# Pooled and banded attention with two routed expert layers: another order of the attention's units, and exponentials that take the maximum as a bias

## The chip, the core and the metric

One NeuronCore of a Trainium2 chip runs the whole program. Its engines work side by side, each through its own queue in order, and wait for each other by semaphores: TensorE (PE) multiplies matrices into PSUM, VectorE (DVE) and ScalarE (ACT) read PSUM and SBUF, GpSimd (POOL) works in SBUF only, SyncE (SP) issues DMAs. The metric is the device time of one execution in microseconds; less is better.

## The reference, cut to what matters

The first stage is attention over q, k and v of shape (4, 8, 576, 64), in two parts that are added; two layers of routed experts follow.

```python
q_d = q.reshape(B, H, Sd, factor, D).mean(axis=3)     # k_d, v_d alike; factor 4, Sd 144
out_d = sm_attn(q_d, k_d, v_d)                        # full attention over 144 means
out_up = np.repeat(out_d, factor, axis=2)
mask = np.abs(pos[:, None] - pos[None, :]) < factor
scores = np.where(mask, scale * (q @ k.T), -1e9)      # a band of 7 keys for each query
...
return out_up + softmax(scores) @ v
...
x = moe(x, ...)     # argmax expert of 8 for each of 2304 tokens, relu(x w1) w2
return moe2(x, ...)
```

## The kernel before

The attention is cut into 34 *units*. A *pooled* unit `pBP` is two heads (pair P) of batch B in the pooled attention: scores of 144 x 144 for each head, held as 72 x (2 heads x 2 halves x 144). A *local* unit `lI` is 128 tokens in all 8 heads, with windows of 70 keys: 128 x (8 x 70). `Order` (line 66) lists the units by hand, and every engine runs through *slots* k = 0, 1, 2, ... with its own piece of the software pipeline:

- TensorE, slot k: scores of unit k, router logits of unit k-6 (local), turning (transposing) the probabilities of k-3, transposing the result rows of k-5 (local), product with v of k-4.
- DVE, slot k: maxima of unit k, row sums of k-1, adding the pooled result for k-4 (local), and the sums over 4 neighbours of q and k for the pooled unit k+2 (`pool_pair`).
- ScalarE, slot k: copy of the logits of k-6, exponentials of k-1, copy of the turned probabilities of k-3, copy of the rows of k-5, copy of the pooled result of k-4.
- POOL, slot k: subtracting the maximum for a local unit k, normalising k-1, and where `v_steps` says so one step of the sum of v over 4 neighbours for a batch.

A unit's scores lie in two of four banks of PSUM, which unit k+2 takes again, so that the scores of k wait until unit k-2 has been read (`s_read`, line 972). For a pooled unit DVE reads them twice: `dmax`, the maximum of each row (L685), then `dprob`, the scores less the maximum (L686), which goes to SBUF. ScalarE takes the exponential of it in place in one instruction (L524), DVE adds up the rows (L703; a column of 1e-9 stands at each row's end) and inverts (L704), POOL multiplies (L394).

v is added over 4 neighbours from `v4` (a part of `staged`, 72 x 2 x 4 x 512) into `v_sum`: batch 0 by DVE in slot 2 (L674 to L676), batches 1 to 3 by POOL in three steps each (L405, L408), in slots 4 to 6, 11 to 13 and 19 to 21. There is one `v4`, so the load for the next batch (L282) waits until the last step of the batch before. SP issues all loads in one order: q and k of batch 0 by pairs of heads, v4, two windows of v, q and k of batch 1 as a whole, two windows, and then what the slots ask for. `pool_pair` waits for its batch's q and k (L664).

The logits of all local units go to one bank, `ps_x`, where the rows are transposed as well, so that transposing the next rows waits for the copy of the logits (line 1046).

Behind the attention come, for each of two layers, the routing on DVE and TensorE and a loop over tiles of 128 tokens, with weights split in two parts. It starts when the last logits are copied.

Of the kernel before, what the change touches and what calls it, by code (L numbers as in the profile page):

```python
# [10 lines left out]
ALU = mybir.AluOpType  # L11
# [26 lines left out]
SP_ROWS = S + 2 * BAND  # L38
WINDOWS, OUTS = 4, 3
# [26 lines left out]
class Order:  # L66


    def __init__(self):
        names = ("p00 p01 p02 p03 l0 p10 l1 p11 l2 p12 l3 p13 l4 p20 l5 p21 l6 p22 l7 p23 l8 "  # L70
# [4 lines left out]
        self.v_steps = {}  # L75
# [13 lines left out]
def attention_moe(nc, q_cols, k_cols, v_rows, w_gates1, moe_w1, moe_w2, w_gate2, w_gate2_t, moe2_w1, moe2_w2, out):  # L89
    ctx = ExitStack()  # L90
    with ctx:
# [63 lines left out]
        kT = sb_early("kT", [P, HP, B * SP_ROWS])  # L155
# [6 lines left out]
        dprob = [sb_early(f"dprob{i}", [HALF, 2, 2, SD + 1]) for i in range(RING)]  # L162
# [68 lines left out]
        qk_first = [sem(f"qk_first{pair}") for pair in range(HP)]  # L231
        qk_in = [None] + [sem(f"qk_in{b}") for b in range(1, B)]
# [8 lines left out]


# [28 lines left out]
        def _(sp):  # L271
            def load_qk(b, pairs, done):
                for cols, dram, rows in ((kT, k_cols, SP_ROWS), (qT, q_cols, S)):
                    sp.dma_start(cols[:, pairs, b * rows:(b + 1) * rows],
                                 dram[:, pairs, b * rows:(b + 1) * rows]).then_inc(done, 16)

            def load_v4(b):
                if b:
                    sp.wait_ge(v_pooled, b)
# [12 lines left out]

            load_qk(0, slice(0, 1), qk_first[0])
            load_qk(0, slice(1, 2), qk_first[1])
            load_qk(0, slice(2, 3), qk_first[2])
            load_qk(0, slice(3, 4), qk_first[3])
            load_v4(0)
            load_windows(0)
            load_windows(1)
            load_qk(1, slice(0, HP), qk_in[1])  # L300
            load_windows(2)
            load_windows(3)
            for slot in order.slots:
                if slot == 2:
                    load_v4(1)
                    load_qk(2, slice(0, HP), qk_in[2])
                if slot in order.v_steps:
                    b, f = order.v_steps[slot]
                    if f == FACTOR - 1 and b + 1 < B:
                        load_v4(b + 1)  # L310
                        if b + 2 < B:
                            load_qk(b + 2, slice(0, HP), qk_in[b + 2])
# [39 lines left out]
        def _(pool):  # L352
# [57 lines left out]
            for k in order.slots:  # L410
# [4 lines left out]
                if k in order.v_steps:  # L415
                    sum_v(*order.v_steps[k])
# [827 lines left out]
```

## Time and profile before

| | us |
|---|---|
| median of 3 runs | 782.36 |
| lowest, highest | 780.44, 783.40 |
| the profiled execution | 783.84 |
| its span, first to last instruction | 782.1 |
| end of the attention in it (last copy of logits, L515) | 155.8 |

| engine | busy us | share |
|---|---|---|
| TensorE, matmuls | 727.1 | 93% |
| DVE | 495.5 | 63% |
| ScalarE | 332.4 | 42% |
| POOL | 190.1 | 24% |

The busy shares are means over stages that have different limits. Line numbers (L282) are those of the kernel before; times of the timeline count from the first instruction. DMAs of the attention's inputs, by size: k of a pair 291 KB, q of a pair 288 KB (a whole batch four times as much), v4 2 x 576 KB, a window of v 140 KB, of which a local unit has two.

### The profile page before, as it was taken

The page shows a single profiled execution, that of the slowest core. Times are in us where ns is not written, and L with a number is a line of the kernel's source. Part 1 is how long each engine was busy: PE and PEld are TensorE (multiplying, and loading weights), DVE is VectorE, ACT ScalarE, POOL GpSimd, SP SyncE. Part 2 cuts the span into 40 slices and gives each one's busy share as a digit, 9 for nine tenths or more (in the row PEclk, how much of TensorE's full clock was granted, in tenths as well). Part 3 has the DMA queues.
Part 4 walks back from the last instruction along what each step waited for, and adds up shares of the span by engine and source line. Part 5 has one row for each costly group of instructions (what it writes and reads, how often), then busy time and mean ns, then how long its engine had stood idle before and what let it go on. Part 6 is the DMA issues. An engine that isn't in the chain of part 4 may idle for free.

```text
span 782.1 us, 15472 instructions
## 1 busy us (share of the span) xinstructions
PE 727.1 (93%) x4867; PEld 598.7 (77%) x4868; DVE 495.5 (63%) x942; ACT 332.4 (42%) x430; POOL 190.1 (24%) x238
## 2 busy tenths in 40 slices
PE   3598999989999999999999989999999999999993
PEld 2377888877888878888778768688888888888882
DVE  8768899289669888889897857613444513646100
ACT  2245456345246444455535350124445524646221
POOL 3378567010111111211111001011222211222111
PEclk9998899889999999999999988899999999999997
DMA  9966322849617544366462602511625624461100
GB/s 252 265 193 171 98 100 87 290 142 362 234 40 221 182 147 158 137 186 229 160 230 93 202 28 61 195 42 63 230 87 205 206 86 141 170 220 40 54 27 17
DMA packets 46582, 118.26 MB, mean 151 GB/s; under 512 B 5943, under 2 KB 5943, under 8 KB 45840
## 3 DMA queue, kind: packets, MB, share of 16 engines
q1 hardware_dynamic: 35552, 88.32, 34.7%
q0 software_dynamic: 7200, 22.55, 8.4%
q10 hardware_dynamic: 3792, 6.87, 2.4%
q8 instruction: 25, 0.41, 0.2%
q14 instruction: 13, 0.11, 0.0%
HBM read 100.68 MB, written 18.09 MB: 152 GB/s over the span
## 4 chain that ended last, share of the span: by engine, by line
PE 63%; DVE 16%; issue 9%; POOL 5%; DVEq 2%; ACT 2%; DMA 2%; POOLq 0%; ACTq 0%; SPq 0%
PE psum L1160 16%; PE psum L1132 15%; PE psum L1138 8%; PE psum L1165 8%; PE psum L1147 4%; DVE w_lo L741 3%; DVE psum L899 2%; PE psum L1118 2%; DMA staged<-in_v_rows 2%; PE psum L1063 2%; PE psum L1056 2%; DVE l_now L899 1%; PE psum L1180 1%; PE psum L1015 1%; DVE hid_lo L888 1%
## 5 line engine op out<-in xcount | busy, mean ns | idle before, releaser
L741 DVE TENSOR_TENSOR w_lo<-staged,w_hi 128x1024 f32 (+1 forms) x128 | 148.0, 1219 | 25.7 <-issue 23.0
L1160 PE MATMUL psum<-w_hi,hid_hi 128*128 128x512 f32 x352 | 141.6, 402 | 4.5 <-ACT hid_hi L595 2.9
L1132 PE MATMUL psum<-w_hi,x_hi 128*128 128x512 f32 x352 | 142.9, 406 | 1.6 <-ACT x_hi L574 1.6
L888 DVE TENSOR_TENSOR hid_lo<-psum,hid_hi 128x1024 fp32r<-128x1024 f32 x44 | 53.7, 1220 | 141.2 <-ACT hid_hi L595 141.2
L1132 PE MATMUL psum<-w_lo,x_hi 128*128 128x512 f32 x352 | 140.3, 399 | 0.0
L1160 PE MATMUL psum<-w_lo,hid_hi 128*128 128x512 f32 x352 | 137.9, 392 | 0.0
L545 ACT ACTIVATE w_hi<-staged 128x1024 f32 (+1 forms) x128 | 124.7, 1048 | 4.1 <-issue 3.7
L568 ACT ACTIVATE y_sb<-psum,gate_list 128x512 f32<-128x512 f32 x44 | 30.3, 690 | 203.3 <-PE psum L1165 200.2
L899 DVE CUSTOM_DVE_ANT_0 psum<-y_sb,wg 128x512 f32<-128x512 f32 x168 | 109.8, 723 | 0.0
L1138 PE MATMUL psum<-w_hi,x_lo 128*128 128x512 f32 x352 | 90.0, 398 | 3.3 <-DVE x_lo L882 3.3
L588 ACT ACTIVATE hid<-psum 128x1024 f32<-128x1024 f32 x44 | 45.2, 1027 | 99.6 <-PE psum L1138 99.6
L1165 PE MATMUL psum<-w_hi,hid_lo 128*128 128x512 f32 x352 | 87.1, 389 | 0.0
L1138 PEld LDWEIGHTS psum<-w_hi,x_lo 128*128 128x128 f32 x352 | 65.7, 188 | 21.4 <-DVE x_lo L882 5.9
L1160 PEld LDWEIGHTS psum<-w_hi,hid_hi 128*128 128x128 f32 x352 | 66.2, 188 | 18.6 <-issue 5.6
L1132 PEld LDWEIGHTS psum<-w_hi,x_hi 128*128 128x128 f32 x352 | 66.7, 190 | 15.4 <-DVE w_lo L741 2.0
L1132 PEld LDWEIGHTS psum<-w_lo,x_hi 128*128 128x128 f32 x352 | 66.8, 190 | 14.8
L1165 PEld LDWEIGHTS psum<-w_hi,hid_lo 128*128 128x128 f32 x352 | 66.1, 188 | 13.7
L1160 PEld LDWEIGHTS psum<-w_lo,hid_hi 128*128 128x128 f32 x352 | 66.2, 188 | 13.1
L882 DVE TENSOR_TENSOR x_lo<-psum,x_hi 128x512 fp32r<-128x512 f32 x44 | 30.2, 687 | 49.1 <-ACT x_hi L574 39.8
L459 POOL DMA_INDIRECT out<-y_sb,dst_now x22 | 22.6, 1029 | 116.6 <-ACT y_sb L568 116.6
L1147 PE MATMUL psum<-ident,hid 128*128 128x128 f32 x352 | 47.3, 279 | 0.0
L442 POOL DMA_INDIRECT x_in<-x_rows,src_now x19 | 23.3, 1226 | 98.6 <-PE psum L1118 98.6
(173 smaller groups left out, 909.7 us busy)
## 6 DMA issues: line engine op xcount, KB each, us to landing
staged<-in_moe_w SPq DMA_DIRECT2D x128, 512.0 KB, 5.4
y_rows<-y_sb POOLq DMA_DIRECT2D x22, 256.0 KB, 4.6
v_win<-in_v_rows SPq DMA_DIRECT2D x36, 140.0 KB
staged<-in_v_rows SPq DMA_DIRECT2D x8, 576.0 KB
x_rows<-x_out ACTq DMA_DIRECT2D x18, 256.0 KB, 2.1
kT<-in_k_cols SPq DMA_DIRECT2D x3, 1164.0 KB, 15.4
qT<-in_q_cols SPq DMA_DIRECT2D x3, 1152.0 KB, 19.0
wg<-in_w_gate_t ACTq DMA_DIRECT2D x1, 2048.0 KB, 11.1
```

The lines of the kernel that those rows point to most:

```text
L545: a.activation(w_hi[:, bass.ds(slot + c * PIECE, PIECE)], staged[:, c * PIECE:(c + 1) * PIECE], ACT.Copy).then_inc(hi_done[half], 1)
L568: a.activation(y_sb[:, :], psum[:, 5, :], ACT.Copy, scale=gate_list[:, bass.ds(j, 1)]).then_inc(y_ev, 1)
L588: a.activation(hid[:, :].rearrange("p (c n) -> p c n", c=2), psum[:, 0:2, :], ACT.Relu).then_inc(h_ev, 1)
L741: w.tensor_tensor(w_lo[:, at], staged[:, c * PIECE:(c + 1) * PIECE], w_hi[:, at].bitcast(F32), ALU.subtract).then_inc(lo_done[half], 1)
L882: w.tensor_tensor(lo, psum[:, 4, :], hi.bitcast(F32), ALU.subtract).then_inc(x_inT_ev, 1)
L888: w.tensor_tensor(lo, psum[:, 2:4, :], hi.bitcast(F32), ALU.subtract).then_inc(hT_lo, 1)
L899: w.tensor_tensor_reduce(psum[:, 6 + e % 2, :], y_sb[:, :], wg2[:, e, :], 1.0, 0.0, ALU.mult, ALU.add, l_now[:, e:e + 1]).then_inc(l_step, 1)
L1132: m.matmul(psum[:, c, :], x_hi[:, i, :], wt[:, o:o + 512], start=(i == 0 and wt is w_hi), stop=False)
L1138: ins = m.matmul(psum[:, c, :], x_lo[:, i, :], w_hi[:, o:o + 512], start=False, stop=(i == KD - 1))
L1147: ins = m.transpose(psum[:, 2 + i // 4, (i % 4) * P:(i % 4 + 1) * P], hid[:, i * P:(i + 1) * P], ident[:, :])
L1160: m.matmul(psum[:, 5, :], hid_hi[:, i, :], wt[:, o:o + DM], start=(i == 0 and wt is w_hi), stop=False)
L1165: ins = m.matmul(psum[:, 5, :], hid_lo[:, i, :], w_hi[:, o:o + DM], start=False, stop=(i == KF - 1))
```

## The change

It has six parts.

1. Order: `l0 l1 p10 l2 p11 l3 p12 p13` stands where `l0 p10 l1 p11 l2 p12 l3 p13` stood. From l4 on the order is as before.
2. Exponentials of pooled units: DVE makes the maximum and multiplies it by minus the scale (a small operation on 72 x 4). ScalarE reads the scores from PSUM in four instructions of 72 x 144, with the maximum as bias, and gives the row sums as it goes. DVE adds 1e-9 to the sums and inverts them. The scores of unit k wait for the exponentials of k-2 where that was pooled.
3. Sums of v: in halves of 512 columns. Batch 0: one half by DVE and one by POOL, in slot 3. Batch 1: two steps in each of slots 6 to 8. Batches 2 and 3: one step in each of slots 10 to 15 and 18 to 23.
4. Loads: q and k by pairs of heads in every batch, with a semaphore for each; the first windows of v ahead of v4.
5. The logits of the last five local units go to a bank of scores that is no longer used.
6. Rows of k are padded from 582 to 592 columns a batch.

```diff
-        names = ("p00 p01 p02 p03 l0 p10 l1 p11 l2 p12 l3 p13 l4 p20 l5 p21 l6 p22 l7 p23 l8 "
+        names = ("p00 p01 p02 p03 l0 l1 p10 l2 p11 l3 p12 p13 l4 p20 l5 p21 l6 p22 l7 p23 l8 "
...
-        for b, slots in ((1, (4, 5, 6)), (2, (11, 12, 13)), (3, (19, 20, 21))):
-            for f, slot in enumerate(slots, 1):
-                self.v_steps[slot] = (b, f)
+        self.v_steps = {k: [] for k in self.slots}
+        self.v_steps[3] = [(0, 1, f) for f in range(1, FACTOR)]
+        for b, slots in ((1, (6, 6, 7, 7, 8, 8)), (2, (10, 11, 12, 13, 14, 15)), (3, (18, 19, 20, 21, 22, 23))):
+            for i, slot in enumerate(slots):
+                self.v_steps[slot].append((b, i // (FACTOR - 1), i % (FACTOR - 1) + 1))
...
+        def logits_bank(i):
+            return 2 * (i % 2) if order.place(("local", i)) + TURN + 3 >= order.n else ps_x
...
             def load_v4(b):
                 if b:
-                    sp.wait_ge(v_pooled, b)
+                    sp.wait_ge(v_pooled, 2 * b)
...
-            load_v4(0)
             load_windows(0)
+            load_v4(0)
             load_windows(1)
-            load_qk(1, slice(0, HP), qk_in[1])
+            load_qk(1, 0)
             load_windows(2)
+            for pair in range(1, HP):
+                load_qk(1, pair)
...
             def sum_v(b, c, f):
...
-                    g.tensor_tensor(total, v4[:, :, 0, :], part, ALU.add).then_inc(v_part, 1)
+                    g.tensor_tensor(total, v4[:, c, 0, :], part, ALU.add).then_inc(v_part, 1)
...
             def exps(k):
...
-                    a.activation(dprob[k % RING][:, :, :, 0:SD], dprob[k % RING][:, :, :, 0:SD], ACT.Exp,
-                                 scale=SCALE / FACTOR ** 2).then_inc(s_exp, 1)
+                    if k >= RING:
+                        act.wait_ge(bank_full, k - RING + 1)
+                    for s in range(2):
+                        for c in range(2):
+                            ins = a.activation(dprob[k % RING][:, s, c, :], pooled_scores(k)[:, s, c, :], ACT.Exp,
+                                               scale=SCALE / FACTOR ** 2, bias=dmax[:, k % RING, s, c:c + 1],
+                                               accum_out=dsum[:, k % RING, s, c:c + 1])
+                    ins.then_inc(s_exp, 1)
...
             def maxima(k):
...
                     chain.link(w.tensor_reduce(top, banks, X_AXIS, ALU.max))
-                    w.tensor_tensor(dprob[k % RING][:, :, :, 0:SD], banks,
-                                    top.unsqueeze(3).to_broadcast([HALF, 2, 2, SD]), ALU.subtract).then_inc(s_read, 1)
+                    w.tensor_scalar(top, top, -SCALE / FACTOR ** 2, None, ALU.mult).then_inc(s_read, 1)
...
                 if order.unit(k, "pooled"):
-                    total, full = dsum[:, k % RING, :, :], dprob[k % RING][:, :, :, :]
+                    total = dsum[:, k % RING, :, :]
+                    chain.link(w.tensor_scalar(total, total, EPS, None, ALU.add))
...
-                if k == 2:
+                if k == 3:
                     sum_first_v()
...
             def scores(k):
                 if k >= 2:
-                    pe.wait_ge(s_read, k - 1)
+                    pe.wait_ge(s_exp if order.unit(k - 2, "pooled") else s_read, k - 1)
...
-                if i:
+                if i and logits_bank(i - 1) == ps_x:
                     pe.wait_ge(l_copy, i)
```

How the instructions stand, at the places that the prediction speaks of. POOL in the head, from its first normalising of a pooled unit (dprob) on; a shift by the maximum reads row_max, a normalising reads dsum or row_sum, and v_sum is the sum of v. Before:

```order
L394 TENSOR_TENSOR dprob<-dprob,dsum 72x4x144 x3
L383 TENSOR_TENSOR prob<-prob,row_max 128x8x70
L394 TENSOR_TENSOR dprob<-dprob,dsum 72x4x144
L405 TENSOR_TENSOR v_sum<-staged 72x1024
L390 TENSOR_TENSOR prob<-prob,row_sum 128x8x70
L408 TENSOR_TENSOR v_sum<-v_sum,staged 72x1024
L383 TENSOR_TENSOR prob<-prob,row_max 128x8x70
L394 TENSOR_TENSOR dprob<-dprob,dsum 72x4x144
L408 TENSOR_TENSOR v_sum<-v_sum,staged 72x1024
```

After:

```order
L395 TENSOR_TENSOR dprob<-dprob,dsum 72x576 x3
L406 TENSOR_TENSOR v_sum<-staged 72x512
L409 TENSOR_TENSOR v_sum<-v_sum,staged 72x512 x2
L384 TENSOR_TENSOR prob<-prob,row_max 128x8x70
L395 TENSOR_TENSOR dprob<-dprob,dsum 72x576
L384 TENSOR_TENSOR prob<-prob,row_max 128x8x70
L391 TENSOR_TENSOR prob<-prob,row_sum 128x8x70 x2
L406 TENSOR_TENSOR v_sum<-staged 72x512
L409 TENSOR_TENSOR v_sum<-v_sum,staged 72x512
L384 TENSOR_TENSOR prob<-prob,row_max 128x8x70
L395 TENSOR_TENSOR dprob<-dprob,dsum 72x576
L409 TENSOR_TENSOR v_sum<-v_sum,staged 72x512
```

Batch 1's sum, which stood right behind the first shift of a local unit, now stands behind the shifts and normalisings of two local units; half of batch 0's sum is new on POOL.

ScalarE in the middle, where pooled and local units alternate (logits are the copy of the router's logits, dprob a pooled exponential, prob a local one, turned the copy of turned probabilities). Before:

```order
L515 ACTIVATE logits<-psum 128x16
L524 ACTIVATE dprob<-dprob 72x4x144
L496 ACTIVATE turned<-psum 72x576
L521 ACTIVATE prob<-prob 128x8x70
L493 ACTIVATE turned<-psum 70x1024
L509 ACTIVATE x_out<-psum 128x512
```

After:

```order
L516 ACTIVATE logits<-psum 128x16
L529 ACTIVATE dprob,dsum<-psum,dmax 72x144 x4
L497 ACTIVATE turned<-psum 72x576
L522 ACTIVATE prob<-prob 128x8x70
L494 ACTIVATE turned<-psum 70x1024
L510 ACTIVATE x_out<-psum 128x512
```

The order is the same, but four instructions that read PSUM and dmax stand for one that worked in SBUF.

SP at the start, from the loads of batch 0's v on. Before:

```order
L282 DMA staged<-in_v_rows 72x2048 x2
L291 DMA v_win<-in_v_rows 70x512 x4
L274 DMA kT<-in_k_cols 128x4x582
L274 DMA qT<-in_q_cols 128x4x576
L291 DMA v_win<-in_v_rows 70x512 x4
L282 DMA staged<-in_v_rows 72x2048 x2
```

After:

```order
L287 DMA staged<-in_v_rows 72x2048 x2
L296 DMA v_win<-in_v_rows 70x512 x2
L279 DMA kT<-in_k_cols 128x592
L279 DMA qT<-in_q_cols 128x576
L296 DMA v_win<-in_v_rows 70x512 x2
L279 DMA kT<-in_k_cols 128x592
L279 DMA qT<-in_q_cols 128x576
```

Batch 1's q and k come pair by pair, the first of them ahead of the third window.

## Rows read from the trace of the kernel before

**Rows 1.** Groups of instructions, 0 to 260 us: busy us, mean ns | idle before.
```profile
L408 POOL TENSOR_TENSOR v_sum<-v_sum,staged 72x1024 f32<-72x1024 f32 x6 | 14.1, 2355 | 0.0
...
L686 DVE TENSOR_TENSOR dprob<-psum,dmax 72x576 f32<-72x576 f32 x16 | 12.1, 753 | 0.5
L703 DVE TENSOR_REDUCE dsum<-dprob 72x4 f32<-72x580 f32 x16 | 11.9, 746 | 1.2 <-ACT dprob L524 1.1
...
L524 ACT ACTIVATE dprob<-dprob 72x576 f32<-72x576 f32 x16 | 10.8, 675 | 16.8 <-DVE dprob L686 16.8
...
L509 ACT ACTIVATE x_out<-psum 128x512 f32<-128x512 f32 x18 | 10.5, 585 | 2.6 <-PE psum L1048 2.6
...
L496 ACT ACTIVATE turned<-psum 72x576 f32<-72x576 f32 x16 | 10.2, 638 | 2.6 <-PE psum L1009 2.6
...
L899 DVE DVE_READ_ACCUMULATOR2_ANT l_now<- 128x1 f32 x40 | 5.5, 138 | 0.0
...
L502 ACT ACTIVATE d_out<-psum 128x144 f32<-128x144 f32 x16 | 4.6, 288 | 5.6 <-ACT x_out L509 4.0 <-PE psum L1028 1.6
...
L568 ACT ACTIVATE y_sb<-psum,gate_list 128x512 f32<-128x512 f32 x6 | 4.1, 688 | 25.4 <-PE psum L1165 25.4
...
L704 DVE RECIPROCAL dsum<-dsum 72x4 f32<-72x4 f32 x16 | 2.8, 174 | 0.5
```

**Rows 2.** Timeline, head of the attention: start, duration, instruction [idle before, releaser].
```profile
21.65 0.71 SPq L282 DMA_DIRECT2D staged<-in_v_rows  x2
...
21.77 1.23 PE L1028 MATMUL psum<-turned,v_sum 72*64 72x144 f32 x8 [1.19 <-DVE v_sum L676]
...
26.99 0.75 DVE L664 TENSOR_REDUCE k_pool<-kT 128x144 f32<-128x576 f32 x1 [3.04 <-DMA qT<-in_q_cols]
...
36.31 2.34 POOL L405 TENSOR_TENSOR v_sum<-staged 72x1024 f32<-72x1024 f32 x1 [4.18 <-DMA staged<-in_v_rows]
...
63.04 1.11 POOL L383 TENSOR_TENSOR prob<-prob,row_max 128x560 f32<-128x560 f32 x1
```

**Rows 3.** Stretches: length, busy us (count) by engine, granted clock, DMA share, GB/s.
```profile
60.00:72.00 12.00, 11.40 (x204) 9.80 (x207) 11.44 (x20) 5.22 (x11) 12.00 (x8) 1.00 0.51 145
72.00:84.00 12.00, 10.14 (x104) 8.39 (x93) 8.87 (x15) 5.92 (x10) 5.67 (x6) 0.58 0.67 167
100.00:120.00 20.00, 18.68 (x319) 15.45 (x320) 18.96 (x33) 11.26 (x21) 12.57 (x11) 1.00 0.29 99
```

**Rows 4.** Timeline of TensorE, products with v of local units, and one wait.
```profile
45.95 1.98 PE L1038 MATMUL psum<-turned,v_win 70*64 70x64 f32 x32
...
55.28 1.15 PE L1038 MATMUL psum<-turned,v_win 70*64 70x64 f32 x32
...
61.24 1.15 PE L1038 MATMUL psum<-turned,v_win 70*64 70x64 f32 x32
...
67.88 1.15 PE L1038 MATMUL psum<-turned,v_win 70*64 70x64 f32 x32
...
74.26 1.89 PE L1056 MATMUL psum<-wg,xT 128*128 128x16 f32 x8 [1.86 <-ACT x_out L509]
...
86.21 1.15 PE L1038 MATMUL psum<-turned,v_win 70*64 70x64 f32 x32
...
123.08 1.15 PE L1038 MATMUL psum<-turned,v_win 70*64 70x64 f32 x32
```

**Rows 5.** Timeline of ScalarE and TensorE around one pooled exponential.
```profile
60.83 0.18 ACT L515 ACTIVATE logits<-psum 128x16 f32<-128x16 f32 x1 [0.50 <-PE psum L1056]
60.91 0.67 ACT L524 ACTIVATE dprob<-dprob 72x576 f32<-72x576 f32 x1
...
62.33 0.71 PE L980 MATMUL psum<-k_pool,q_pool 64*72 64x144 f32 x8
```

**Rows 6.** DMA issues from 46 to 72 us: size, median us to landing.
```profile
kT<-in_k_cols SPq DMA_DIRECT2D x1, 1164.0 KB, 11.3
```

**Rows 7.** Timeline of TensorE at the end of the attention.
```profile
151.94 1.09 PE L1048 MATMUL psum<-ident,xT 128*128 128x128 f32 x4 [0.36 <-ACT logits L515]
```

More of the change, by code:

```diff
@@ L230, in attention_moe @@
         lo_done = [sem("w1_lo_done"), sem("w2_lo_done")]
-        qk_first = [sem(f"qk_first{pair}") for pair in range(HP)]
-        qk_in = [None] + [sem(f"qk_in{b}") for b in range(1, B)]
+        qk_in = [[sem(f"qk_in{b}_{pair}") for pair in range(HP)] for b in range(B)]
         v_in = [sem(f"v_in{r}") for r in range(WINDOWS)]
@@ L271, in _, with load_qk @@
         def _(sp):
[L272 to L275, printed above, removed]
+            def load_qk(b, pair):
+                for cols, dram, rows in ((kT, k_cols, K_COLS), (qT, q_cols, S)):
+                    sp.dma_start(cols[:, pair, b * rows:(b + 1) * rows],
+                                 dram[:, pair, b * rows:(b + 1) * rows]).then_inc(qk_in[b][pair], 16)
             def load_v4(b):
                 if b:
-                    sp.wait_ge(v_pooled, b)
+                    sp.wait_ge(v_pooled, 2 * b)
                 for c in range(2):
@@ L291, in load_windows @@
                     sp.dma_start(v_win[:, i % WINDOWS, half, :], v_rows[at:at + KS, :]).then_inc(v_in[i % WINDOWS], 16)
[L293 to L296, printed above, removed]
+            for pair in range(HP):
+                load_qk(0, pair)
+            load_windows(0)
             load_v4(0)
-            load_windows(0)
             load_windows(1)
-            load_qk(1, slice(0, HP), qk_in[1])
+            load_qk(1, 0)
             load_windows(2)
+            for pair in range(1, HP):
+                load_qk(1, pair)
             load_windows(3)
             for slot in order.slots:
[L304 to L309, printed above, removed]
+                for b, c, f in order.v_steps[slot]:
+                    if c == 1 and f == FACTOR - 1 and b + 1 < B:
                         load_v4(b + 1)
-                        if b + 2 < B:
-                            load_qk(b + 2, slice(0, HP), qk_in[b + 2])
+                        for pair in range(HP if b + 2 < B else 0):
+                            load_qk(b + 2, pair)
                 if order.unit(slot - 3, "local"):
@@ L396, in normalise, with sum_v @@
                                     ALU.mult).then_inc(s_norm, 1)
-            def sum_v(b, f):
-                total, part = v_sum[:, b % 2, :, :], v4[:, :, f, :]
+            def sum_v(b, c, f):
+                total, part = v_sum[:, b % 2, c, :], v4[:, c, f, :]
                 if f == 1:
@@ L414, in _ @@
                     normalise(k - 1)
-                if k in order.v_steps:
-                    sum_v(*order.v_steps[k])
+                for step in order.v_steps[k]:
+                    sum_v(*step)
             for layer in range(2):
@@ L662, in pool_pair @@
                 at = b % 2 * SD
-                dve.wait_ge(qk_first[pair] if b == 0 else qk_in[b], 32)
+                dve.wait_ge(qk_in[b][pair], 32)
                 w.tensor_reduce(k_pool[:, pair, at:at + SD],
-                                kT[:, pair, b * SP_ROWS + BAND:b * SP_ROWS + BAND + S].rearrange("p (j f) -> p j f", f=FACTOR),
+                                kT[:, pair, b * K_COLS + BAND:b * K_COLS + BAND + S].rearrange("p (j f) -> p j f", f=FACTOR),
                                 X_AXIS, ALU.add).then_inc(pooled, 1)
@@ L984, in scores @@
                 i = order.units[k][1]
-                for got in qk_first if i == 0 else ():
+                for got in qk_in[((i + 1) * P - 1) // S]:
                     pe.wait_ge(got, 32)
-                last = ((i + 1) * P - 1) // S
-                if last:
-                    pe.wait_ge(qk_in[last], 32)
                 banks = local_scores(k)
@@ L1054, in gate_logits @@
                 pe.wait_ge(x_copy, i + 1)
+                if logits_bank(i) != ps_x:
+                    pe.wait_ge(s_read, order.n)
+                    pe.wait_ge(l_copy, i - 1)
                 for pair in range(HP):
-                    ins = m.matmul(psum[:, ps_x, 0:2 * E], xT[i % 3][:, pair, :], wg1[:, pair, :],
+                    ins = m.matmul(psum[:, logits_bank(i), 0:2 * E], xT[i % 3][:, pair, :], wg1[:, pair, :],
                                    start=(pair == 0), stop=(pair == HP - 1))
```

35 lines of the change are left out of this document (17 added, 18 removed).

## The prediction

> **What bounds the kernel now.** I read the busy shares of the page first: TensorE is busy nearly everywhere, but that says little, so I went to the stages. The change touches only the attention, which ends when the last router logits are copied at about 156 us of the 782.1; behind it everything starts from that end, and its instructions stay as they are. So the question is how much earlier the attention ends. I then read the timeline of this part, the busy times by line [rows 1] and by stretch [rows 3], and the chain of waits.
>
> Three stages have three limits. Call a slot one step of the software pipeline, and a pair one pooled plus one local unit.
>
> *The head, to about 55 us*, is set by loads and by POOL. The first sum of v lets TensorE go on only at 21.77; DVE stands 3.04 us until all of batch 1's q and k is there, at 26.99; POOL stands 4.18 us for batch 1's v, which was issued at 21.65 and comes at 36.31. Then it adds v in three pieces of 2.35 us between its other work [rows 1, 2]. The columns call the clock full in this stretch, but matmuls of the same line take 1.98 us for 32 at 45.95 and 1.15 us from 55.28 on [rows 4]: up to there they ran at the lower level, 1.2 GHz.
>
> *The middle, 55 to 123 us*: from the local unit l1 to l11, 67.8 us [rows 4]. At full clock, with nothing to wait for, TensorE needs 5.96 us for a pair (55.28 to 61.24). The stretch holds nine pairs and one local unit alone. For the latter I allow 3.5 us, as a local unit has most of a pair's matmuls; so TensorE's own need is 9 x 5.96 + 3.5 = 57.1 us, and 10.7 us are lost. Two pairs, 67.88 to 86.21, took 18.33 us at a granted clock of 0.58 [rows 3, 4]; the seven others took (67.8 - 18.33 - 3.5) / 7 = 6.6 us each, so that 5.1 us are lost to the clock, after TensorE had stood for 1.86 us before 74.26. The other 5.6 us are DVE's and POOL's: DVE is busy 18.96 of 20 us from 100 to 120, and POOL 12.00 of 12 us from 60 to 72 [rows 3].
>
> *The end, 123 to 156 us*, is TensorE at its own pace, then a few turns of TensorE and ScalarE.
>
> **The change part by part.**
>
> *DVE.* Each of the 16 pooled units loses a subtraction of 753 ns and a row sum of 746 ns. It gains two operations on 72x4, for which I take the reciprocal's row of 174 ns, so 1.50 - 0.35 = 1.15 us less [rows 1]. At 6.6 us a pair DVE was as good as full; at 5.45 it no longer sets the pace.
>
> *ScalarE.* One exponential of 675 ns becomes four of 72x144 from PSUM, each with a pointer bias and a row sum. The nearest row is the copy of 144 columns from PSUM, 288 ns. A pointer adds what y_sb's 688 has over x_out's 585: 0.10 us. Neighbours overlap by some 0.09 us (at 60.83 a copy of 0.18 starts, and the next instruction starts 0.08 later). That makes about 0.30 us each, and 1.3 us for four, if the sum is free. If each also costs an accumulator read like DVE's, 138 ns, it is 1.85 us, and without overlap as well 2.1 [rows 1, 5]. I take 1.6, between the first two, and keep 1.3 to 2.1. So ScalarE is 0.9 us longer in each pooled unit. It has the time: its pair is some 4.0 us of work in 6, and 4.9 after.
>
> *The new wait.* The scores of unit k now wait for the exponentials of k-2, where they waited for DVE's subtraction. The exponential can start behind the logits copy, at 60.91; TensorE's next pooled scores, which take the same banks, start at 62.33 [rows 5]. There is room for 62.33 - 60.91 = 1.4 us. With 1.6 us TensorE stands 0.2 us in every pair, with 1.3 not at all, with 2.1 for 0.7 us. Behind the scores wait the turning of the next probabilities and all else on TensorE; behind the longer exponentials on ScalarE waits the copy of turned probabilities, which TensorE wants 0.65 us later, so that it adds nothing up to about 1.6.
>
> The Trainium skill has a rule against this part. "VectorE: DVE Perf Modes", section on the TRN2 errata, says that every instruction pays a fixed latency, so that many small tiles cost more than one large, and asks for 512 elements or more. The copies from PSUM agree in kind: 288 ns for 144 columns, 638 for four times as many [rows 1]. By its table ScalarE from PSUM needs 172 cycles plus the columns, an estimate of 0.26 us each and 1.05 us for four; TensorE would then never wait. That is taken up below as a rival.
>
> *The order and the sums of v.* The 18 local and 16 pooled units are the same; l1 comes before p10, and p12 and p13 stand together. Batch 1's v is wanted two slots later (6 to 8 instead of 4 to 6), in halves. Its load is issued when the first sum is done, now split between DVE and POOL: POOL's three half pieces end at some 22 us against 21.65, and the load may come at the same 36.3 us, since the bytes ahead of it are the same. But by then POOL has done the work of two more slots. With q and k by pairs DVE doesn't wait: pair 0 of batch 1 has 4.6 MB in front of and in it, against 6.3 MB that landed by 26.99, so it comes at about 20 us, and is wanted at about 21. Following the queues with the durations of these rows: TensorE begins slot 5 at some 23.6 us, where it now waits beyond 26.99; POOL stands from 31 to 36.3, then adds, and is through with batch 1 at about 46, as before, but with slot 8 instead of slot 6. TensorE, still at the lower clock, comes to the scores of l4 at about 56 instead of 59.1, and 1.4 us further in other work. That is 4.5 us. If the clock rises earlier, because TensorE then works from 22 us on without standing for loads, it is up to 8. I take 5. Below, it is 2 if the load of batch 2's v is late: issued at about 45.5 and wanted at 50, while the load of k right behind it before took 11.3 us [rows 6]. POOL would start l4's shift at 60.6 and not at 57, against 63.04 before [rows 2].
>
> *POOL in the middle.* One half piece in each of twelve slots instead of six whole ones. A half piece is at most half of 2.355 us [rows 1], so POOL needs per pair three operations of 1.12 and two of 1.18, 5.7 us, just under TensorE's. Its lumps, which held up a shift and through it ScalarE, are gone.
>
> *Middle, summed.* Nine pairs of 5.96 + 0.2 and 3.5 are 58.9 us against 67.8: 8.9 us, of which 5.1 are the dip of the clock, which I expect not to recur, since TensorE's idle pieces of 0.2 us are no longer than those from 100 to 120, where it was busy 18.68 of 20 us and the clock stayed at 1.00 [rows 3].
>
> *Tail.* The last five logits get a bank of their own; transposing the next rows waits no longer for their copy. Those waits were 0.36 us twice (the second in [rows 7]), half of which may come back in the wait for x_out: 0.4 us. Nothing else: four memsets less, and k rows 1.7% longer, are under 0.1.
>
> **Sum:** 5 + 8.9 + 0.4 = 14.3 us. Some of this will meet a wait that I haven't seen; for that I give back 1.5. The profiled execution took 783.84 us (span 782.1), so 771.0. That execution is 1.5 us above the median of 782.36, inside its own spread, so I leave the number there.
>
> **The rivals.**
> - *A second dip (20%).* The lower clock comes back somewhere in the middle, as at 72 us. It costs the same 5.1 us: 776.1.
> - *Free sums (12%).* Four exponentials fit in 1.4 us and the clock rises early in the head. 0.2 x 9 = 1.8 us and 3 us more: about 766. The copy of 288 ns speaks for the first half. The table of the page above, that of "VectorE: DVE Perf Modes" in the Trainium skill, would give this case too.
> - *The loads still set the head (10%).* The order then doesn't do what it is for: v of batch 1 later than 36.3 or v of batch 2 at 57, head gain 2 instead of 5, and ScalarE at 1.85 us makes TensorE stand 0.45 us a pair, 2.2 us more than summed; with a dip as well, 771 + 3 + 2.2 + 5.1 = 781.3: no change.
> - *ScalarE becomes the bound (8%), slower.* Four exponentials with their reads at 2.1 us or above: TensorE stands 0.7 us in each pair, 4.5 us more than summed (0.5 us over nine pairs); it would then stand a tenth of the time, against 1.32 of 20 us from 100 to 120, where the clock held, so that it falls twice, 10.2 us; and head gain only 2. 771 + 4.5 + 10.2 + 3 = 789. It decides from an exponential group of about 1.9 us on, and only with the clock; against it speaks the 288 ns.
>
> **How the numbers follow.** My forecast has 50%, 767 to 775. Range: 763, below the free sums, to 780, above a second dip; it leaves out the last two rivals. A measurement of this kernel tells 0.5%, 3.9 us, from no change: faster is below 778.4. Faster: 50 + 12 and most of the second dip, 76%. Same 15%, slower 9%.
>
> **What would show it.** In the changed profile: (1) rows of an exponential of 72x144 near 0.4 us, with or without a row for an accumulator read; from the first to the last of four 1.6 us. (2) TensorE's scores waiting for ScalarE, 0.2 us a pair. (3) No DVE wait for q or k near 27 us, the POOL wait for v near 31 to 36 with l1 already normalised, l4's shift at 57. (4) From l1's to l11's product with v 59 to 61 us, clock 1.00 throughout. (5) DVE's busy share from 60 to 120 down by a sixth. (6) The last logits copied at 142 to 144 us, and everything behind shifted by the same. I am wrong if the clock falls in the middle, if the copies of turned probabilities are late behind the exponentials, or if POOL stands for batch 2's v for more than 4 us.

## The result, and the profile after

| | before | after |
|---|---|---|
| median (runs) | 782.11 (4) | 776.48 (4) |
| lowest, highest | 780.44, 783.40 | 775.01, 776.76 |
| the profiled execution | 783.84 | 776.74 |
| its span | 782.1 | 775.1 |
| last router logits copied, end of the attention | 155.8 | 151.3 |

The ratio is 0.9933, with a 95% interval of [0.9909, 0.9956]: 5.6 us faster, where the forecast of 771.0 is 11.1 us below the same median. The sign was right and the time is inside the range of 763 to 780, but half of the gain is missing. It lies within 0.4 us of what the first rival gave, "a second dip": 776.1. The ratios here and below compare fast executions alone, while a median can include one in a slower state of the chip (779.06 of v_by_half, 777.73 of half_old_head).

The timeline of TensorE, products with v of some local units, in the profile after (start, duration, instruction [idle before, releaser]). They answer to [rows 4]; l1, l3, l4, l5, l9, l10, l11, l12 in this order:

```profile
42.95 1.23 PE L1041 MATMUL psum<-turned,v_win 70*64 70x64 f32 x32
...
59.11 1.15 PE L1041 MATMUL psum<-turned,v_win 70*64 70x64 f32 x32
...
74.50 1.98 PE L1041 MATMUL psum<-turned,v_win 70*64 70x64 f32 x32
83.61 1.15 PE L1041 MATMUL psum<-turned,v_win 70*64 70x64 f32 x32
...
106.44 1.15 PE L1041 MATMUL psum<-turned,v_win 70*64 70x64 f32 x32
113.46 1.15 PE L1041 MATMUL psum<-turned,v_win 70*64 70x64 f32 x32
119.95 1.15 PE L1041 MATMUL psum<-turned,v_win 70*64 70x64 f32 x32
126.09 1.15 PE L1041 MATMUL psum<-turned,v_win 70*64 70x64 f32 x32
```

The same 32 matmuls take 1.98 us at 74.50 and 1.15 us elsewhere: the lower level of the clock is back in the middle. By stretch, after (length, busy us (count) of PE, PEld, DVE, ACT and POOL, granted clock, DMA share, GB/s), to be read beside [rows 3]:

```profile
40.00:52.00 12.00, 10.54 (x109) 8.50 (x100) 9.79 (x17) 6.58 (x17) 10.43 (x9) 0.72 0.50 144
52.00:64.00 12.00, 10.44 (x200) 8.75 (x200) 9.34 (x18) 8.74 (x34) 8.06 (x7) 1.00 0.98 306
64.00:84.00 20.00, 18.54 (x198) 14.81 (x198) 12.73 (x24) 8.08 (x25) 10.60 (x11) 0.57 0.47 124
84.00:124.00 40.00, 38.68 (x707) 32.42 (x706) 34.86 (x64) 27.93 (x84) 28.76 (x26) 1.00 0.28 92
```

The last two of these in the kernel before:

```profile
64.00:84.00 20.00, 17.54 (x229) 14.55 (x227) 16.38 (x28) 9.56 (x17) 13.67 (x11) 0.75 0.53 141
84.00:124.00 40.00, 38.05 (x704) 32.35 (x704) 36.02 (x61) 22.51 (x43) 26.38 (x21) 1.00 0.27 91
```

From 64 to 84 us the clock is 0.57, where it was 0.75. What went before the fall stands in the timeline after, from 55 us on:

```profile
55.94 1.27 POOL L406 TENSOR_TENSOR v_sum<-staged 72x512 f32<-72x512 f32 x1 [4.45 <-DMA staged<-in_v_rows]
...
57.83 1.75 DVE L706 TENSOR_SCALAR dsum<-dsum 72x4 f32<-72x4 f32 x1
...
59.51 1.12 POOL L384 TENSOR_TENSOR prob<-prob,row_max 128x560 f32<-128x560 f32 x1
...
60.72 0.67 ACT L522 ACTIVATE prob<-prob 128x560 f32<-128x560 f32 x1 [1.84 <-DVE dmax L692]
...
61.98 0.69 PE L1012 MATMUL psum<-ident,dprob 72*72 72x72 f32 x8 [1.07 <-ACT turned L497]
...
63.06 0.66 PE L1051 MATMUL psum<-ident,xT 128*128 128x128 f32 x4 [0.38 <-DVE xT L719]
...
65.56 0.88 PE L1031 MATMUL psum<-turned,v_sum 72*64 72x144 f32 x5 [1.46 <-issue]
66.37 1.24 PE L986 MATMUL psum<-k_pool,q_pool 64*72 64x144 f32 x8
```

Read it downwards. POOL stands 4.45 us for batch 2's v, which comes at 55.94. Behind it in POOL's queue are a normalising, the next half step of that sum, and only then the shift of l4, at 59.51, 2.5 us later than forecast. ScalarE's exponential of l4 follows at 60.72. By the program it waits for the shift, which ends at 60.63; the row names L692 because that ends 0.03 us later. Behind the exponential comes the copy of turned probabilities, and TensorE, which needs it, stands 1.07 us. With 0.38 and a hole of 1.46 us in which the profile shows nothing that it waits for, that is 2.9 us without work, and from 66.37 on its matmuls take the long time.

ScalarE's group of four, after (here and in the ledger below, the price that the forecast put at 1.6 us):

```profile
89.41 0.37 ACT L529 ACTIVATE dprob<-psum,dmax 72x144 f32<-72x144 f32 x1
89.68 0.19 ACT L529 ACTIVATION_READ_ACCUMULATOR dprob<-psum,dmax 72x1 f32 x1
...
90.49 0.38 ACT L529 ACTIVATE dprob<-psum,dmax 72x144 f32<-72x144 f32 x1
90.75 0.20 ACT L529 ACTIVATION_READ_ACCUMULATOR dprob<-psum,dmax 72x1 f32 x1
```

From 89.41 to 90.95 it is 1.54 us, an instruction every 0.36 us.

And the head, after, the answer to [rows 2]:

```profile
19.13 0.69 DVE L680 TENSOR_TENSOR v_sum<-staged 72x512 f32<-72x512 f32 x1 [3.19 <-DMA staged<-in_v_rows]
...
19.85 1.63 DVE L681 TENSOR_TENSOR v_sum<-v_sum,staged 72x512 f32<-72x512 f32 x1
21.01 3.26 POOL L409 TENSOR_TENSOR v_sum<-v_sum,staged 72x512 f32<-72x512 f32 x2
...
24.42 1.23 PE L1031 MATMUL psum<-turned,v_sum 72*64 72x144 f32 x8 [6.52 <-POOL v_sum L409]
```

The first sum of v is ready 2.65 us later than before (24.42 against 21.77), yet from there on TensorE has work but for 1.46 us at 41.68, behind which the first low stretch lies (44.1 to 50.8). It reaches l4's scores at 54.22 (59.08 before).

### The profile page after: what moved, and what is told of

The parts are those of the page before. It is cut to its first block, busy times and chain, and to the rows that moved or that the text cites. A ratio compares the mean times of both kernels' runs of the same rounds, so it can differ in the third digit from the quotient of the medians.

```text
span 775.1 us, 15645 instructions
## 1 busy us (share of the span) xinstructions
PE 726.5 (94%) x4867; PEld 596.1 (77%) x4868; DVE 485.0 (63%) x938; ACT 346.0 (45%) x542; POOL 194.9 (25%) x250
## 4 chain that ended last, share of the span: by engine, by line
PE 63%; DVE 13%; issue 9%; DMA 4%; POOL 3%; ACT 3%; DVEq 2%; SPq 1%; POOLq 0%; ACTq 0%
PE psum L1166 16%; PE psum L1138 15%; PE psum L1144 8%; PE psum L1171 8%; DMA staged<-in_v_rows 4%; DVE w_lo L747 3%; PE psum L1153 3%; DVE psum L905 3%; PE psum L1062 2%; PE psum L1124 2%; PE psum L1018 1%; DVE l_now L905 1%; PE psum L1186 1%; POOL v_sum L409 1%; DVE hid_lo L894 1%
```

## The experiments

Eleven kernels ran, in four sets, each set with the kernel before beside it on the same chip. The medians of that kernel were 780.89 to 781.62 us there, so the ratios carry the comparison.

| kernel | median us | ratio to before | 95% interval |
|---|---|---|---|
| exp_only | 786.07 | 1.0053 | [1.0028, 1.0079] |
| order_only | 772.18 | 0.9897 | [0.9860, 0.9933] |
| v_by_half | 769.65 | 0.9835 | [0.9789, 0.9880] |
| fed | 773.12 | 0.9900 | [0.9864, 0.9936] |
| v_late | 775.97 | 0.9930 | [0.9905, 0.9956] |
| no_sums | 774.21 | 0.9911 | [0.9876, 0.9945] |
| half_old | 767.91 | 0.9833 | [0.9798, 0.9869] |
| half_old_head | 766.71 | 0.9846 | [0.9795, 0.9898] |
| best_new | 771.69 | 0.9898 | [0.9853, 0.9943] |
| best_old | 765.90 | 0.9826 | [0.9786, 0.9866] |
| best_no_sums | 768.12 | 0.9835 | [0.9795, 0.9875] |

exp_only ran once more for a second profile (782.64).

### Is the missing half the wait for batch 2's v? (v_by_half)

```diff
-            def load_v4(b):
-                if b:
-                    sp.wait_ge(v_pooled, 2 * b)
-                for c in range(2):
+            def load_v4(b, cs=(0, 1)):
+                for c in cs:
+                    if b:
+                        sp.wait_ge(v_pooled, max(2 * b - 1 + c, 2))
...
-                    pool.wait_ge(v4_in, 32 * b + 32)
+                    pool.wait_ge(v4_in[c], 16 * b + 16)
...
-                dve.wait_ge(v4_in, 32)
+                dve.wait_ge(v4_in[0], 16)
```

> The changed kernel with one edit: the load of each half of the next batch's v waits only for the sum of the same half, and has its own semaphore, so that the first half of batch 2's v is issued at about 42 instead of 47 us and lands at about 50 instead of 55.9. Theory A (POOL's wait of 4.45 us for batch 2's v made it late with l4's shift, TensorE stood at 62 and 65 us for it, and the clock fell to 1.2 GHz from 66 to 81 us): POOL waits under 1 us there, l4's shift comes at 57 instead of 59.5, TensorE has no wait over 0.5 us from 55 to 66, the clock stays at 1.00 there, and the time is 770 to 772. Rival B (the low stretch has nothing to do with these waits): POOL's wait goes, but the clock falls for some 15 us in the same part, 775 to 776.

Measured: 769.65 us, ratio 0.9835. POOL's timeline has no wait for the load of batch 2 any more (a step starts at 47.33, straight behind other work), and the clock by stretch is full where it was 0.57:

```profile
44.00:52.00 8.00, 6.35 (x90) 5.62 (x91) 5.08 (x11) 5.94 (x22) 5.86 (x6) 0.69 0.99 269
52.00:64.00 12.00, 11.96 (x180) 9.98 (x181) 9.70 (x19) 7.05 (x20) 8.07 (x8) 0.92 0.90 257
64.00:84.00 20.00, 17.67 (x334) 14.24 (x324) 18.83 (x32) 14.02 (x42) 15.82 (x15) 1.00 0.44 123
```

TensorE stands there no longer than 0.31 us at once from 55 to 66, as theory A said. Rival B falls. The products with v of l3 and l5:

```profile
56.95 1.15 PE L1042 MATMUL psum<-turned,v_win 70*64 70x64 f32 x32
...
72.41 1.15 PE L1042 MATMUL psum<-turned,v_win 70*64 70x64 f32 x32
```

They are 15.5 us apart, against 24.5 in the changed kernel (59.11 to 83.61). So the stand and the low clock behind it cost 9.0 us in that profile. The same holds in every kernel here that loads v by halves: l3 to l5 takes 15.3 to 15.5 us in all six, and the clock is 1.00 from 64 to 84.

One low stretch is left, from 46 to 54 us, right behind another stand of TensorE, of 1.62 us at 46.37. And part of the gain is the head: batch 1's v landed at 32.17 here, at 36.27 in the changed kernel. The edit has a share in that, since DVE now waits for the first half of batch 0's v alone and begins to add at 15.84 (19.13 in the changed kernel); how much of it is the edit and how much the scatter of the landings is open.

### Is it the standing that brings the low clock? (fed)

```diff
+            def fill(k, count):
+                if order.unit(k - TURN - 2, "local"):
+                    pe.wait_ge(l_copy, order.units[k - TURN - 2][1])
+                for _ in range(count):
+                    m.matmul(psum[:, ps_x, 0:P], earlier[:, :], ones[:, :], start=True, stop=True)
...
+                if k in {9: 10, 14: 8}:
+                    fill(k, {9: 10, 14: 8}[k])
```

> The changed kernel with 18 matmuls of 128x128 added on TensorE whose result nobody reads: 10 in the slot in which it stood 1.46 us at 40.2 us, 8 in the slot in which it stood 1.07 us at 61 us, each ahead of the turning that waited. POOL's wait for batch 2's v stays. Theory A (the clock falls because TensorE stands): the stretches of low clock at 44 to 50 and at 66 to 81 us shrink or go; the time is 771 to 774. Rival B (they come anyway, or what decides is something else than these waits): both stay, and the time is 776 to 777.

Measured: 773.12 us, 0.9900. In the profile the first fill stands at 39.66, the second at 64.62:

```profile
39.66 2.50 PE L1075 MATMUL psum<-ones,earlier 128*128 128x128 f32 x20
...
50.99 1.89 PE L1062 MATMUL psum<-wg,xT 128*128 128x16 f32 x8 [1.62 <-ACT x_out L510]
...
64.62 2.05 PE L1075 MATMUL psum<-ones,earlier 128*128 128x128 f32 x16
```

The stretch from 64 to 84 us ran at a granted clock of 1.00, although POOL stood 5.16 us for batch 2's v, longer than in the changed kernel. The first low stretch did not go but moved to 51 to 60 us: it begins behind a stand of 1.62 us at 50.99 in a slot that was not filled. By the ratios the kernel lies 2.6 us under the changed one, although some 4.5 us of its work is needed by nobody; the two intervals overlap.

The run speaks against POOL's lateness as such, and less clearly for the standing. The second fill had nothing to fill: TensorE came to l5's scores only at 63.97 (60.19 in the changed kernel), when ScalarE's copy of turned probabilities was already done at 63.75, so it would not have stood there anyway. order_only (below) shows the same without any fill. Its batch 2's v came as late as in the changed kernel, POOL stood as long, and TensorE came to l5's scores at 63.53 and did not stand:

```profile
56.00 1.27 POOL L406 TENSOR_TENSOR v_sum<-staged 72x512 f32<-72x512 f32 x1 [4.60 <-DMA staged<-in_v_rows]
```

Its l3 to l5 takes 15.5 us, at a granted clock of 1.00 from 64 to 84. In these profiles the late load had its price only where TensorE came to l5's scores early, at 60.19 us in the changed kernel, 60.55 in v_late and 59.86 in no_sums.

### A larger dose, which was none (v_late)

```diff
                         for pair in range(HP if b + 2 < B else 0):
                             load_qk(b + 2, pair)
+                            if b == 1 and pair == 1:
+                                load_v4(b + 1)
```

> The changed kernel with batch 2's v loaded later, not sooner: its two DMAs are issued behind two of the four pairs of batch 3's q and k, so 1.16 MB more are ahead of them, some 4.5 us at 262 GB/s (the rate of 52 to 56 us). Theory A (the wait of POOL for this v is on the path, and drags a stretch of low clock behind it): v lands at about 60.5 instead of 55.9, POOL stands 9 us, TensorE stands some 4 us more between 55 and 66, the clock falls again, and the time is 780 to 783. Rival B (POOL has room there, and the low stretch is not tied to it): 776 to 777.

Measured: 775.97 us, no change from the changed kernel, so the number is rival B's. But the edit did not do what it was to do. The loads of q and k wait for nobody, so SP issued them at 41.08, while the DMA engines had little to do, and v itself at 45.63; it came at 56.32, as late as ever:

```profile
56.32 1.27 POOL L409 TENSOR_TENSOR v_sum<-staged 72x512 f32<-72x512 f32 x1 [6.42 <-DMA staged<-in_v_rows]
...
62.35 0.69 PE L1015 MATMUL psum<-ident,dprob 72*72 72x72 f32 x8 [1.08 <-ACT turned L500]
```

So the dose was not raised, and the run decides nothing between the theories. It is a second execution of the same chain: v at 56.3, a stand of 1.08 us at 62, and a clock of 0.59 from 64 to 84 us.

### The two halves of the change apart (order_only, exp_only)

order_only is the changed kernel with the old exponentials, exp_only the kernel before with the new ones:

```diff
-                    w.tensor_scalar(top, top, -SCALE / FACTOR ** 2, None, ALU.mult).then_inc(s_read, 1)
+                    w.tensor_tensor(dprob[k % RING][:, :, :, 0:SD], banks,
+                                    top.unsqueeze(3).to_broadcast([HALF, 2, 2, SD]), ALU.subtract).then_inc(s_read, 1)
```

> The changed kernel with the exponentials of the kernel before (DVE subtracts and adds up rows); order, loads, halves of v, bank of the last logits and padding stay as changed. Theory A: DVE is again the limit in the middle (18.9 of 20 us from 100 to 120), the first sum of v is still split and late (about 24.4 us), and the order saves only what the head saves, 2 us: about 780. Theory B (the order is the whole gain of 5.6 us): 776.5.

> The kernel before with the new exponentials alone (maximum as a bias, four instructions from PSUM with their row sums); order, loads and sums of v stay. Theory A (the two halves of the change save in different stages, and the exponentials save DVE's 1.15 us per pooled unit in the middle): the head is as before (the product with v of l1 still at about 55 us), DVE busy 18 us less over the attention, TensorE waits for the exponentials 0.1 to 0.3 us at a time, but POOL's six whole steps of the sum of v (2.35 us) stay, so that of the 5.6 us that DVE and POOL cost in the middle about half comes back: 779 to 780. Theory B (the new wait of the scores for the exponentials costs TensorE as much as DVE saves): 782, no change. If in this kernel the clock stays at 2.4 GHz in the middle: 5 us less than that, 774.

Measured: order_only 0.9897, exp_only 1.0053. I had 780 (or 776.5) for the first and 779 to 780, or 782, for the second, so both missed: the order does more than I thought and the exponentials do harm. The order, the loads and the half steps of v bring 8.1 us by the points, the exponentials take some back; alone they make the kernel before slower.

The first profile of exp_only, its slowest execution, had batch 0's v at 19.86 us and batch 1's q and k at 30.50, with 5.0 and 5.8 us of waiting on DVE. Was that the change's doing?

> The same kernel as exp_only, a second profile. In the first, batch 0's v landed at 19.86 us although nothing in its loads differs from the kernel before, where DVE did not wait for it at 17.09. Theory H (landings in the head vary by 2 us and more from one execution to the next, and that profile was the slowest of its kernel): v lands at 17 to 18.5 us, batch 1's q and k near 27, the execution takes 783 to 786. Rival I (the quicker exponentials' traffic holds up the loads): the same landings, 19.9 and 30.5 us, 789 to 791.

```profile
17.04 1.22 DVE L679 TENSOR_TENSOR v_sum<-staged 72x1024 f32<-72x1024 f32 x1 [2.82 <-DMA staged<-in_v_rows]
...
26.86 0.75 DVE L669 TENSOR_REDUCE k_pool<-kT 128x144 f32<-128x576 f32 x1 [4.94 <-DMA qT<-in_q_cols]
```

It was not (theory H): landings in the head differ by 3 us between two executions of one kernel. In this execution (782.64) q and k land as in the kernel before, and DVE merely stands longer for them: 4.94 instead of 3.04 us. In the head the quicker DVE waits for loads.

### What the exponentials cost (no_sums, half_old, best_new, best_old, best_no_sums)

no_sums leaves `accum_out` away and lets DVE add up the rows as before.

> The changed kernel without the row sums on ScalarE: four exponentials of 72x144 from PSUM with the bias, but DVE adds up the rows as in the kernel before (746 ns per pooled unit). Theory C (what costs is ScalarE's group of four, of which the accumulator reads are a part): the pitch falls from 0.36 to about 0.29 us, the group from 1.55 to 1.2 us, TensorE no longer waits for it, and the time is 773 to 775, 2 to 3 us under the changed kernel. Rival G (DVE's 0.75 us is on the path, or the pitch stays 0.36): 776 to 778.

Measured: 774.21, inside theory C's band, though its ratio of 0.9911 is not told from the changed kernel's 0.9933. The group of four, as one row of its timeline, and the product of l11 and l12 in that kernel:

```profile
88.33 1.17 ACT L529 ACTIVATE dprob<-psum,dmax 72x144 f32<-72x144 f32 x4
```

```profile
117.83 1.15 PE L1040 MATMUL psum<-turned,v_win 70*64 70x64 f32 x32
123.80 1.15 PE L1040 MATMUL psum<-turned,v_win 70*64 70x64 f32 x32
```

Without the reads the group is 1.17 us and the pair 5.97; with them 1.54 and 6.14 (119.95 to 126.09). The pair is 6.13 or 6.14 in every kernel here with the row sums on ScalarE, and 5.96 to 5.98 in every one without. Sixteen times 0.17 us are 2.7 us, an estimate for all pooled units from this one pair.

This kernel also bears on the clock. POOL stood 5.16 us for batch 2's v, and TensorE's matmuls took the long time again from 59.86 on, behind a stand of only 0.58 us:

```profile
58.19 0.67 PE L1011 MATMUL psum<-ident,dprob 72*72 72x72 f32 x8 [0.58 <-POOL dprob L395]
...
59.86 1.21 PE L999 MATMUL psum<-kT,qT 64*64 64x70 f32 x32
```

They did so until about 80, and l3 to l5 took 23.9 us.

half_old, half_old_head, best_new and best_old all have v loaded by halves. best_new has batch 0's v ahead of the windows and its sum on DVE in slot 2 as well; best_old is best_new with the old exponentials; half_old_head is the same with the sum in slot 3.

> The kernel v_by_half (each half of v4 loaded as soon as the same half is summed) with the exponentials of the kernel before. Theory C (new, after the first four runs: the four exponentials save DVE's time where TensorE was not waiting for DVE, and cost TensorE about 0.2 us at each pooled unit, some 3 us in all): no wait of TensorE for the exponentials, full-clock pair l11 to l12 5.97 instead of 6.14 us, and 765 to 768. Rival D (without the new exponentials DVE is full, 1.15 us more per pooled unit, and holds up the row maxima, so that TensorE stands for it): 771 to 774.

Measured: 767.91, theory C's band, but 0.9833 against 0.9835 of v_by_half is no difference. The partners that ran beside each other said more:

> The changed kernel with three edits: loads of v by half as in v_by_half, batch 0's v loaded ahead of the first windows, and its sum wholly DVE's, in slot 2. New exponentials. It serves as the partner of best_old in the same call: by theory C (the new exponentials cost TensorE about 0.2 us per pooled unit) it is 2 to 3 us above best_old; by rival J (in the head, and where the clock is low, they save as much as they cost later) the two are within 1 us. Expected itself: 767 to 770, with the first sum done at 20.5 to 21.5 us.

> The kernel best_new with the exponentials of the kernel before. Theory C: 764 to 766, the fastest. Theory E again (DVE alone and as early as in the kernel before): the first sum is done at 21.6 us, batch 1's v is issued at 21.7 instead of 24.1 us in half_old_head; if the DMA queues are full anyway, it lands no earlier than there and the time is that of half_old_head, 766.7.

Measured: best_new 771.69, above its expected 767 to 770, and best_old 765.90, inside its 764 to 766: 5.8 us apart where theory C had 2 to 3, with intervals that just overlap. Four pairs of kernels thus differ in the exponentials alone: 1.0053 against 1, 0.9933 against 0.9897, 0.9835 against 0.9833, 0.9898 against 0.9826. New less old is +0.53, +0.36, +0.02 and +0.72%, on average 0.4%, 3.2 us. Single pairs are too noisy for more; that the exponentials gain something is what none of them shows. best_no_sums (four exponentials, rows added by DVE) was to tell whether the reads are all of it:

> The kernel best_new without the row sums on ScalarE (four exponentials with the bias, DVE adds up the rows), as no_sums was to the changed kernel. Theory C in its narrow form (what the new exponentials cost is the accumulator read, 0.09 us each, that makes the group of four 1.55 instead of 1.17 us and TensorE stand 0.17 us in a pair): the pair l11 to l12 takes 5.97 us and the time is that of best_old, 765 to 767. Rival K (four instructions instead of one cost as such, with or without the read): 769 to 772, as best_new.

Measured: 768.12, between the two cases (765 to 767, and 769 to 772), with the pair l11 to l12 at 5.97 us. Whether the reads are all of it stays open.

The head: half_old_head's expectation was that DVE alone is quicker than both engines together.

> The kernel half_old with two edits in the head: the load of batch 0's v comes ahead of the first windows again, and its sum is wholly DVE's in three instructions of 72x1024 (in slot 3). Theory E (while both engines add, DVE's and POOL's instructions are stretched from 0.69 to 1.63 and from 1.26 to 1.63 us, so that the split saves nothing): the first sum is done at 22 to 22.8 instead of 25.9 us in the kernel with the old exponentials, batch 1's v is issued 2 to 3 us earlier, and the whole is 1 to 2.5 us shorter than half_old. Rival F (the DMA queues are full anyway until 36 us, so that an earlier issue does not land earlier): batch 1's v lands within 0.5 us of half_old's and the time is the same.

Its first sum ended at 24.1 and TensorE went on at 24.21, against 25.88 in half_old; the forecast of 22 to 22.8 missed because DVE came to the sum only at 19.45, behind the maxima of slot 3. In slot 2 (best_new) DVE began at 16.82 and TensorE went on at 20.77:

```profile
16.82 1.22 DVE L685 TENSOR_TENSOR v_sum<-staged 72x1024 f32<-72x1024 f32 x1 [2.51 <-DMA staged<-in_v_rows]
...
20.77 1.23 PE L1036 MATMUL psum<-turned,v_sum 72*64 72x144 f32 x8 [2.79 <-DVE v_sum L687]
```

Batch 1's v then landed at 32.90. The times, 766.71 and 765.90 against 767.91, don't tell these three apart.

best_old is the fastest by its median and its ratio: 0.9826 is 13.6 us under the kernel before, where the change has 5.2 us by its ratio of 0.9933.

## Why the prediction was half right

| stage (profiled executions) | forecast | measured |
|---|---|---|
| head, to l4's scores | 5 | 59.08 - 54.22 + 1.4 = 6.3 |
| middle, from there to l11's product | 8.9 | (123.08 - 59.08) - (119.95 - 54.22) - 1.4 = -3.1 |
| tail, to the last logits | 0.4 | (155.8 - 123.1) - (151.3 - 120.0) = 1.4 |
| behind the attention | 0 | 626.3 - 623.9 = 2.4 |
| reserve | -1.5 | |
| sum | 12.8 | 7.0 |

The 1.4 us are the other work that the prediction counts as done by l4's scores: l1's logits, and l2's product in place of p11's.

**The step that failed is the middle.** It had two terms of the sum that were mis-sized, and instead of 8.9 us gained it lost 3.1.

*The dip (5.1 us).* The prediction held that it would not recur, "since TensorE's idle pieces of 0.2 us are no longer than those from 100 to 120". The idle pieces made by ScalarE's exponentials were indeed that small. But the argument looked only at the pieces that the exponentials make, not at the ones that loads make. The low stretch came back, 15 us long (66.4 to 81.4) after 2.9 us of standing. With the stand it cost 9.0 us (24.5 against 15.5 us from l3 to l5), so that the 5.1 us did not come back and 3.9 more went. v_by_half took away the late load and the stand with it, and the stretch from 64 to 84 us ran at full clock. The prediction had the means: it worked out that batch 2's v, issued at 45.5 (it was 47.22), might be wanted before it was there, and named as its point of failure "if POOL stands for batch 2's v for more than 4 us". It stood 4.45 us. That was booked as a head gain of 2 instead of 5, when its price lies in the middle. The head itself gave 1.3 us more than forecast.

*DVE's and POOL's 5.6 us, less the new wait (3.8 us).* I took the shortest pair, 5.96 us, for TensorE's need in every pair and the rest for waiting. It isn't: l9 to l10 takes 7.04 us before and 7.02 after (106.44 to 113.46), since two local units in a row put two sets of logits into one pair. From 84 to 124 us TensorE was busy 38.05 of 40 us before, so that at most 1.95 us were to be had in five pairs and a unit; 38.68 after. The whole gain from l5 to l11 is (123.08 - 86.21) - (119.95 - 83.61) = 0.5 us, 3.3 us short of the term. For this stretch the busy time of TensorE was the right view, and the forecast had left it aside at once.

**Points of the prediction's own list.**
1. An exponential takes 372 ns and its accumulator read 198 ns; from the first to the last of four 1.54 us (forecast 1.6). Right.
2. TensorE stands 0.17 us in a pair (forecast 0.2). Right, and none of the four pairs of kernels above shows a gain that pays for it.
3. No wait for q or k: right. v of batch 1 at 36.27 (36.3): right. Slot 5 began at 25.57, not 23.6, since the first sum was late; l4's shift came at 59.51, not 57.
4. l1 to l11 in 59 to 61 us at full clock: missed, 77.0 us (42.95 to 119.95). Part of that is a fault of the marker: in the new order l1's product comes before p10's, so that one unit more lies behind it, and the first low stretch too.
5. DVE's busy share from 60 to 120 us down a sixth: it fell from 52.53 to 47.92 us, 9%. The small operations on 72x4, booked at 0.174 us each, took 0.41 and 0.42 us on average; see below.
6. Last logits at 142 to 144: 151.3.

**The half pieces of v** are 1.26 to 1.28 us, more than half of 2.355, where I had said "at most half". Six of them are 7.6 us where three whole steps were 7.1.

**The rivals.** The second dip came, but that the time lies so near its 776.1 is luck. The middle fell 12.0 us short, about 9.0 by the dip (5.1 not regained and 3.9 more lost) and 3.3 by the other term, and 6.2 were made up elsewhere: 1.3 in the head, 1.0 in the tail, 1.5 that the reserve had set aside, and 2.4 behind the attention. That part took 624 to 629 us in the profiles of the other kernels, so the last is scatter. "Free sums" didn't come: the read costs. "The loads still set the head" came for its mechanism (batch 2's v), without its price there. "ScalarE becomes the bound" was too dark: the group never reached 1.9 us.

## What to carry to other kernels

At full clock, a gain in a pipeline that TensorE fills is at most the time in which TensorE does nothing in that stretch: read that first, and only then what the neighbours are busy with. In three of the five kernels here that keep the late load it was followed by stands of TensorE of 0.6 to 2.9 us and by a low clock for 15 to 20 us, together 8 to 9 us; look for the next load that will be late once the work in front of it is quicker, and issue each part of a buffer's refill as soon as that part is free. To take work from an engine that doesn't limit and give it to one in TensorE's chain cost 0.17 us a pair here, although both had room.

## What the runs showed of the hardware that I had not expected

- **Two engines adding at once gain nothing.** In the head DVE's half sum takes 1.63 us for 72x512 beside POOL's, and 0.69 us for the first step; POOL's takes 1.63 instead of 1.26. DVE alone does the whole 72x1024 in 1.22 us (best_new), and the whole sum in 3.8 us (16.82 to 20.62), where the two together took 5.1 (19.13 to 24.27). The Trainium skill, page "SBUF — State Buffer", section "Who interferes with whom", says that a DVE instruction with two SBUF inputs contends with a GpSimd instruction that reads SBUF; the trace agrees.
- **A tiny operation on DVE can take ten times its time.** L706, 72x4, has a median of 162 ns, but took 1.75 us at 57.83, until POOL's step of the sum ended at 59.55; its mean over the 16 is 417 ns. The reduction and reciprocal beside it were not stretched. The same section of the Trainium skill's page says that `tensor_scalar` can enter a two-port mode, in which it contends with GpSimd, and that the one that issues second is fully blocked. That fits the end at 59.58, but no run here took the mode away.
- **The accumulator read on ScalarE** lasts 198 ns but costs 0.09 us each in the pitch (1.54 against 1.17 us for four).
- **A hole without a reason**: 1.46 us between two matmuls of one group, at 65.56 after, and 0.94 us at 83.54 in order_only, behind which the clock fell there too. The DMA share was 0.88 around the first and 0.68 around the second. What TensorE waited for is not shown.
- **A stand is not always followed by a fall of the clock, and the length of one stand does not decide it.** In half_old TensorE stood 1.11 us before 78.89, and its matmuls kept the short time from there to 124 us; best_old, best_no_sums and half_old_head have a stand of 1.06 to 1.11 us near 70 and a clock of 1.00 from 64 to 84. In no_sums the matmuls grew long behind a stand of 0.58 us. What decides was not settled.
